# The first mixture's input sums moved into the retention, and its eight experts' products batched

## The diff under test

- The column maximum is kept as a running one. After every four chunks their logits (128 tokens x 4 chunks x 32 slots) are transposed to one 128x128 tile, its rows' maximum is joined with the maximum so far, the exponentials are taken against it, transposed back, and four matmuls sum `d^T x` of the four chunks; VectorE scales the old sum (`part`) by `shrink` and adds the new one. Five groups lie inside the retention, the sixth after it.
- `x` is kept in a ring of six chunks, not for all 24; the freed space makes 11 weight slots of the 8 before. 32 quarters, all eight `w1`, are issued first: 22 with the chunks, 10 behind the last chunk's loads. `w2` of experts 0 and 1 waits for the end of the retention, `w2` of expert `e` >= 2 for the first layer of expert `e - 2`, whose slot it takes; the last comes in quarters.
- All eight first layers accumulate in one PSUM tile: the stationary of expert `e` is the slot inputs with every other expert's slots set to zero. One copy in two halves, eight transposing matmuls, eight masked relus, then all eight second layers accumulate in one PSUM tile, and one copy gives `acc`.
- The normalised row weights and their parts for the routing table (`rows`) are computed after the slot inputs instead of before them.
- The retention's loops are written out (no `Fori`).

```diff
-NS = 8
+NS = 11
+GROUP = 4
+RING = 6
-FIRST = 5
+FIRST = 8
 # SyncE: loads
-                if 2 <= n < FIRST * QUARTERS + 2:
-                    ...
-            first_w2(2); first_w1(3); first_w2(3)
-            for e in range(4, E + 1):
-                    sp.wait_ge(h_ready, e - 3)
-                    first_w1(e)
-                    sp.wait_ge(o_ready, e - 4)
-                    first_w2(e - 1)
+                if n >= 2:
+                    first_quarter(n - 2)
+            for m in range(NT - 2, FIRST * QUARTERS):
+                first_quarter(m)
+            sp.wait_ge(y_ready, NT + 2)
+            sp.wait_ge(qkT_ready, NT)
+            load_w2(w2, 0, FIRST)
+            sp.wait_ge(y_ready, NT + 3)
+            load_w2(w2, 1, FIRST + 1)
+            for e in range(2, E - 1):
+                sp.wait_ge(h_ready, e - 1)
+                load_w2(w2, e, e - 2)
+            sp.wait_ge(h_ready, E - 2)
+            # w2 of the last expert into slot E - 3, in four quarters
 # ScalarE
+            def exp_group(g):
+                act.wait_ge(neg_max_ready, g + 1)
+                if g:
+                    nc.scalar.activation(shrink[g % 2], neg_max[(g - 1) % 2], ACT.Exp, scale=-1.0, bias=neg_max[g % 2])
+                nc.scalar.activation(weightT, psK[:, 0:P], ACT.Exp, bias=neg_max[g % 2], accum_out=group_sum[g % 2]
+                                     ).then_inc(group_exp, 1)
 # VectorE
+            def add_group(g):
+                dve.wait_ge(group_x_ready, g + 1)
+                if g:
+                    dve.wait_ge(group_added, g)
+                    V.scalar_tensor_tensor(part[:, :], part[:, :], shrink[g % 2], psQ[:, :], ALU.mult, ALU.add
+                                           ).then_inc(group_added, 1)
 # TensorE, transposes of q and k of chunk n
+                if n >= GROUP + 4 and n % GROUP == 0:
+                    pe.wait_ge(group_added, n // GROUP - 1)
...
+                if n >= GROUP + 2 and n % GROUP == 2:
+                    pe.wait_ge(group_exp, n // GROUP)
+                if n >= GROUP + 3 and n % GROUP == 3:
+                    pe.wait_ge(weight_copied, n // GROUP)
 # TensorE, sums of a group
+            def sum_x(g):
+                pe.wait_ge(weight_copied, g + 1)
+                pe.wait_ge(x_kept, GROUP * (g + 1) + 1)
+                for r in range(GROUP):
+                    last = mm(psQ[32 * r:32 * r + 32, :], weight[:, r * SL:(r + 1) * SL], ring[(GROUP * g + r) % RING],
+                              start=True, stop=True)
+                last.then_inc(group_x_ready, 1)
 # TensorE, at the end of chunk n
+                if n >= GROUP and n + 1 < NT:
+                    pe.wait_ge(qkT_copied, n + 2)
+                if n >= GROUP and n % GROUP == 0:
+                    transpose_group(n // GROUP - 1)
+                if n >= GROUP and n % GROUP == 1:
+                    transpose_weight(n // GROUP - 1)
+                if n >= GROUP and n % GROUP == 2:
+                    sum_x(n // GROUP - 1)
 # TensorE, experts
+            def first_layer(e):
+                pe.wait_ge(slotT_copied, e + 1)
+                pe.wait_ge(w_in[e], 16 * QUARTERS)
+                for f in range(2):
+                    for j in range(KD):
+                        last = mm(psA[32 * j:32 * j + 32, f * 512:(f + 1) * 512], own_slots[e][:, j * SL:(j + 1) * SL],
+                                  W[:, e * SLOT + j * F + f * 512:e * SLOT + j * F + (f + 1) * 512],
+                                  start=(e == 0), stop=(e == E - 1))
+            for e in range(E):
+                first_layer(e)
+            # transposes of hp, eight masked relus on VectorE (hs[e])
+            for e in range(E):
+                second_layer(e)
```

More of the change, by code:

```diff
@@ L91, in retention_two_mixtures @@
         LT = in_w(P)
+        weightT, weight = in_w(P), in_w(P)
+        ring = [in_w(DM) for _ in range(RING // 2)]
         def rounded(name, base, start, size):
@@ L112, in retention_two_mixtures @@
         stage = rounded("stage", X_at, 3 * F, F)[:, :]
[L113 to L114 removed]
+        hp = X[:, 8 * F:9 * F]
+        hs = [X[:, 9 * F + e * KF * SL:9 * F + (e + 1) * KF * SL] for e in range(E)]
         phis = sb("phis", [P, KD * SL])
@@ L141, in retention_two_mixtures @@
         junk = part
+        own_slots = ([Ed[:, e * KD * SL:(e + 1) * KD * SL] for e in range(6)]
+                     + [part[:, e * KD * SL:(e + 1) * KD * SL] for e in range(2)])
         ss = sb("ss", [P, NT])
@@ L198, in retention_two_mixtures @@
         attention_done = sem("attention_done")
-        w_in = [sem(f"w_in{n}") for n in range(NS)]
+        w_in = [sem(f"w_in{n}") for n in range(WS)]
         w_used = sem("w_used")
@@ L400, in keep_x @@
                 act.wait_ge(x_ready, n + 1)
[L401 to L405, removed]
+                nc.scalar.activation(ring[n % RING], psX, ACT.Copy).then_inc(x_kept, 1)
+            def exp_group(g):
[4 more added lines that the diff above has]
+                                     ).then_inc(group_exp, 1)
@@ L406, in chunk, with copy_weight @@
+            def copy_weight(g):
+                act.wait_ge(weight_ready, g + 1)
+                nc.scalar.activation(weight, psK[:, 0:P], ACT.Copy).then_inc(weight_copied, 1)
+            copy_qkT(1, 0)
+            for n in range(NT):
+                if n:
                     copy_LT(n - 1)
-                if not last:
-                    copy_qkT(n + 2, c + 1)
-                if not first:
+                if n + 1 < NT:
+                    copy_qkT(n + 2, n + 1)
+                if n:
@@ L410, in chunk @@
                     keep_x(n - 1)
                 act.wait_ge(y_ready, n + 4)
-                nc.scalar.activation(xT[c % 2].rearrange("p (jj o) t -> p o jj t", o=2),
+                nc.scalar.activation(xT[n % 2].rearrange("p (jj o) t -> p o jj t", o=2),
                                      y_banks.rearrange("p o (jj t) -> p o jj t", t=P), ACT.Copy).then_inc(xT_copied, 1)
[L415 to L419, removed]
@@ L420, in _ @@
-            for c in range(1, CH):
-                chunk(B - 1, c, last=(c == CH - 1))
+                if n >= GROUP and n % GROUP == 0:
+                    exp_group(n // GROUP - 1)
+                if n >= GROUP and n % GROUP == 1:
+                    copy_weight(n // GROUP - 1)
             copy_LT(NT - 1)
             keep_x(NT - 1)
-            act.wait_ge(col_shifted, 1)
-            nc.scalar.activation(Ed[:, :], Ed[:, :], ACT.Exp).then_inc(col_exp, 1)
+            exp_group(NT // GROUP - 1)
@@ L427, in _ @@
+            copy_weight(NT // GROUP - 1)
+            act.wait_ge(lead_ready, 1)
+            nc.scalar.activation(last_shrink, lead, ACT.Exp).then_inc(lead_exp, 1)
             act.wait_ge(row_shifted, 1)
             nc.scalar.activation(Cw[:, :], Cw[:, :], ACT.Exp).then_inc(row_exp, 1)
[L430 to L436, removed]
+            for f in range(2):
+                if f == 0:
+                    act.wait_ge(h_half, 1)
+                else:
+                    act.wait_ge(h_ready, E)
+                nc.scalar.activation(hp[:, f * 512:(f + 1) * 512], psA[:, f * 512:(f + 1) * 512], ACT.Copy
+                                     ).then_inc(h_copied, 1)
@@ L437, in _ @@
+            for e in range(2):
+                act.wait_ge(cT_ready, e + 1)
+                nc.scalar.activation(cT_all[:, e * 3 * P:(e + 1) * 3 * P], psK[:, 0:3 * P], ACT.Copy
+                                     ).then_inc(cT_all_copied, 1)
             act.wait_ge(emb_root, 1)
@@ L576, in _, with scale_k @@
             pool.wait_ge(consts_in, 16)
-            def scale_k(b, c):
-                pool.wait_ge(k_in[c % 3], 32 * b + 16 * (c // 3 + 1))
+            def scale_k(n):
+                c = n % CH
+                pool.wait_ge(k_in[n % 3], 16 * (n // 3 + 1))
                 fac = const("kf")[:, c * H:(c + 1) * H].unsqueeze(2).broadcast_to([P, H, D])
-                nc.gpsimd.tensor_tensor(ks[c % 2].rearrange("p (h d) -> p h d", h=H),
-                                        qkv[c % 3][1].rearrange("p (h d) -> p h d", h=H), fac, ALU.mult
+                nc.gpsimd.tensor_tensor(ks[n % 2].rearrange("p (h d) -> p h d", h=H),
+                                        qkv[n % 3][1].rearrange("p (h d) -> p h d", h=H), fac, ALU.mult
                                         ).then_inc(ks_ready, 1)
[L585 to L600, removed]
+            scale_k(0)
+            scale_k(1)
+            for n in range(NT - 2):
+                c = n % CH
+                if c < CH - 1:
+                    pool.wait_ge(update_ready, n - n // CH + 1)
+                pool.wait_ge(scores_ready, n + 1)
+                scale_k(n + 2)
             pool.wait_ge(row_parts, 2)
@@ L686, in _ @@
             V = nc.vector
-            V.memset(acc[:, :], 0.0).then_inc(zeros_ready, 1)
+            V.memset(part[:, :], 0.0).then_inc(zeros_ready, 1)
             V.memset(onesn[:, :], 1.0)
@@ L702, in copy_logits, with max_group, sum_group @@
```

(218 more changed lines are left out.)

229 lines of the change are left out of this document (95 added, 134 removed).

## The computation

```python
# retention: y[t] = scale * q[t] . state,  state = gamma * state + k[t] v[t]^T    (B, H, S, D = 4, 8, 768, 64)
x = attn_out.transpose(0, 2, 1, 3).reshape(B * S, H * D)      # 3072 x 512

# first mixture: phi 512 x 32, w1 8 x 512 x 1024, w2 8 x 1024 x 512
logits = x @ phi                                              # 3072 x 32
d = np.exp(logits - logits.max(0, keepdims=True))             # softmax over the 3072 tokens
d /= d.sum(0, keepdims=True) + 1e-09
slot_input = (d.T @ x).reshape(E, S_per_e, D)                 # 8 x 4 x 512
for e in range(E):
    h = np.maximum(slot_input[e] @ w1[e], 0.0)
    slot_out[e] = h @ w2[e]
c = np.exp(logits - logits.max(1, keepdims=True))             # softmax over the 32 slots
c /= c.sum(1, keepdims=True) + 1e-09
out = c @ slot_out.reshape(n_slots, D)
# second mixture: each token to its expert, two layers, times its gate
```

## Baseline

| what | before |
|---|---|
| time, median of 3 runs | 394.05 us |
| the profiled execution: its own time | 391.82 us |
| the profiled execution: span | 389.9 us |
| TensorE matmul busy (share of the span) | 345.1 us (89%) |
| VectorE busy | 143.5 us (37%) |
| ScalarE busy | 135.7 us (35%) |
| GpSimd busy | 109.2 us (28%) |
| moved by DMA | 67.27 MB |

### Profiler output for the unedited kernel

One profiled execution on the slowest core, in us unless ns is written; L12 is line 12 of the kernel. 1 busy time (PEld: TensorE's weight loads), 2 busy tenths in 40 slices (PEclk: granted clock), 3 DMA queues, 4 the chain that ended last, 5 costly groups with the idle time before them and its releaser, 6 DMA issues.

```text
span 389.9 us, 8448 instructions
## 1 busy us (share of the span) xinstructions
PE 345.1 (89%) x3231; PEld 264.3 (68%) x3232; DVE 143.5 (37%) x242; ACT 135.7 (35%) x222; POOL 109.2 (28%) x111
## 2 busy tenths in 40 slices
PE   5999999999999489998974369999999999999990
PEld 4888887888888324453443037888888888888880
DVE  2555546555543562111124999222202222012200
ACT  4444554444454412121210054443422444224300
POOL 4322121223221004000000036645445544453231
PEclk9999999999999978988995588999999999999996
DMA  9999999999993298999940840211111111110110
GB/s 203 243 253 258 259 250 270 254 255 257 265 258 73 82 402 292 407 400 397 392 163 2 297 148 24 74 45 62 62 42 67 40 61 61 40 69 27 58 57 30
DMA packets 94243, 67.27 MB, mean 173 GB/s; under 512 B 77224, under 2 KB 77432, under 8 KB 94208
## 3 DMA queue, kind: packets, MB, share of 16 engines
q1 hardware_dynamic: 90096, 57.25, 52.6%
q0 software_dynamic: 4096, 9.53, 6.8%
q10 hardware_dynamic: 16, 0.02, 0.0%
HBM read 58.91 MB, written 7.88 MB: 171 GB/s over the span
## 4 chain that ended last, share of the span: by engine, by line
PE 80%; DMA 9%; DVE 3%; issue 2%; ACT 1%; POOL 1%; SPq 1%; DVEq 0%; POOLq 0%
PE ps L1306 31%; DMA W<-in_moe_w_dram 8%; PE psAB L1079 6%; PE psAB L1105 6%; PE ps L1042 3%; PE ps L1095 3%; PE ps L1383 3%; PE psAB L1111 3%; PE psAB L1164 3%; PE ps L1197 3%; PE psAB L1297 3%; PE ps L1045 3%; PE ps L1058 3%; PE psAB L1051 2%; PE ps L1141 2%
## 5 line engine op out<-in xcount | busy, mean ns | idle before, releaser
L931 DVE SCALAR_TENSOR_TENSOR h_low<-psAB,h_high 128x1024 fp32r<-128x1024 f32 x24 | 28.3, 1220 | 98.2 <-ACT h_high L493 98.2
L581 POOL TENSOR_TENSOR W<-W,cst 128x512 f32<-128x512 f32 x24 | 28.2, 1175 | 88.2 <-DMA W<-in_k_dram 72.4
L505 ACT ACTIVATE yout<-ps,gates 128x512 f32<-128x512 f32 x24 | 16.6, 690 | 88.0 <-PE ps L1306 86.4
L616 POOL DMA_INDIRECT part<-token_rows,token x24 | 23.2, 967 | 84.5 <-DVE token L887 73.8
L1306 PE MATMUL ps<-w_high,h_high 128*128 x176 | 44.7, 396 | 0.0
L1306 PE MATMUL ps<-w_low,h_high 128*128 x176 | 43.5, 389 | 0.0
L1306 PE MATMUL ps<-w_high,h_low 128*128 x176 | 43.5, 389 | 0.0
L622 POOL DMA_INDIRECT out_dram<-yout,target x24 | 24.3, 1011 | 62.1 <-ACT yout L505 61.5
L709 DVE TENSOR_TENSOR W<-psAB,cst 128x1024 f32<-128x1024 f32 x24 | 29.4, 1225 | 30.3 <-PE psAB L1079 30.3
L1306 PEld LDWEIGHTS ps<-w_high,h_low 128*128 128x128 f32 x176 | 33.0, 188 | 6.9
L1306 PEld LDWEIGHTS ps<-w_low,h_high 128*128 128x128 f32 x176 | 33.0, 188 | 7.0 <-issue 0.2
(11 more groups left out here) (205 smaller groups left out, 468.7 us busy)
## 6 DMA issues: line engine op xcount, KB each, us to landing
W<-in_moe_w_dram SPq DMA_DIRECT2D x11, 2048.0 KB, 19.5
W<-in_moe_w_dram SPq DMA_DIRECT2D x20, 512.0 KB, 5.2
W<-in_q_dram SPq DMA_DIRECT2D x24, 256.0 KB, 5.3
W<-in_k_dram SPq DMA_DIRECT2D x24, 256.0 KB, 6.0
W<-in_v_dram SPq DMA_DIRECT2D x24, 256.0 KB, 6.0
W<-in_moe_w_dram SPq DMA_DIRECT2D x2, 1024.0 KB, 6.2
w_raw<-in_moe_w_dram SPq DMA_DIRECT2D x4, 512.0 KB, 10.0
token_rows<-rows POOLq DMA_DIRECT2D x4, 384.0 KB, 11.2
```

The source lines that it names most:

```text
L581: nc.gpsimd.tensor_tensor(ks[c % 2].rearrange("p (h d) -> p h d", h=H), qkv[c % 3][1].rearrange("p (h d) -> p h d", h=H), fac, ALU.mult).t ...
L616: nc.gpsimd.indirect_dma_start(out=srt[v], out_offset=None, in_=token_rows, in_offset=bass.IndirectOffsetOnAxis(ap=token[:, WT * i + v:WT ...
L931: V.scalar_tensor_tensor(h_low[u][:, part_of], psAB[:, part_of], 0.0, h_high[u][:, part_of].bitcast(fp32), ALU.max, ALU.subtract).then_inc ...
```

## Measured

New time over old: 0.9637, so faster.

The changed kernel takes 380.16 us (median of 10 runs, 379.25 to 382.61) against 394.9 us of the kernel before on the same chips (10 runs, 392.6 to 396.79). The ratio is 0.9637, 95% interval 0.9606 to 0.9668: 3.6% faster, about 14.3 us (the two medians differ by 14.7). The profiled execution has a span of 377.5 us, 12.4 us less than the 389.9 us of before; that trace of before comes from an execution of 391.82 us, quicker than all ten of these, so the traces show some 2 us less gain than the medians.

The account below looks back on a forecast made before the run. Retention was taken as bound by TensorE (5.14 us a chunk), the first mixture by weight loads. `acc` some 19 us earlier, less 3 us for a lower clock, made a net gain of 16.5 us: 377.5 us, between 371.5 and 385.

Parts of the forecast that it names:

- the retention grows, and the gap behind it shrinks by as much: End of retention: five groups add about 7 us, last chunk ends near 136 us, first layers start near 145 against 147.45.
- the gain is in the loads: First mixture: TensorE gains little; earlier weight loads bring the last quarter near 183 us and `acc` some 19 us earlier.
- the first mixture before the change was bound by its weight loads: Kernel before, first mixture: weight loads set its end, the chain ending in a 22.26 us DMA wait, `acc` at 203.9 us.
- when the loads end: Load queue: last `w1` near 134 us, `w2` of experts 0 and 1 by 145, last quarter near 183.
- The ten extra quarters: Load queue in the retention: ten more quarters of weights run from about 121 us.
- from the last load to `acc`: End of first mixture: last quarter lands near 183 us, `acc` is complete near 184.5.
- 3 us more for the routing behind it: Routing behind the first mixture: 3 us taken off the gain for a lower granted clock, as TensorE idles more between loads.
- the way to the slower side, 397 us: Retention: each group holds TensorE up 5 us and the clock falls, adding 30 us, whole about 397 us; slower given 0.03.

## Afterwards

### Why the prediction was right, and where it was wrong

**The main cause.** The time up to the complete `acc` was set by two chains that ended together, and the change shortened both. One is the loads: 33.6 MB of weights, of which 23.1 MB were still to come when the queue stood nearly still from 122 to 136 us (46 GB/s): the free slots were full, and the next load waited 13.2 us for the end of the retention; the last load landed at 201.1 us. The other is TensorE's work on the experts one by one: 50.2 us busy in the 55.9 us from 147.4 to 203.3 us. With 11 slots, a ring of six chunks of `x` and all `w1` first, the queue runs without a break and the last load lands at 191.2 us. With batching TensorE does all first layers in 15.5 us and the transposes once instead of eight times, and waits for the loads at the end. In the changed kernel each half without the other gives little: with the batching kept and the loads held to the end of the retention it took 394.88 us (ratio 0.9982, 0.9944 to 1.0021), the last load landing at 204.0 us and `acc` following at 206.0; with the early loads kept and the experts one by one it took 391.86 us (0.9914, 0.9883 to 0.9945), all loads there by 187.5 us and `acc` only at 202.5. Together they give 380.16 us (0.9637). Not shown is what batching alone would give the kernel of before: with the loads held back they are issued 8.2 us later than there, since the running sums lengthen the retention.

**Right: the forecast time, in part by luck.** 377.5 us (371.5 to 385) was forecast as a gain of 16.5 us; the measured gain is 14.3 us, and 380.16 us lies in the range. Two errors cancel in part. `acc` was forecast at 184.5 us, 19.4 us earlier than before, and came at 193.0, 10.9 us earlier; behind it 3 us were taken off, and 1.5 us were won. The traces show 12.4 us of gain in all, the ratio of the runs 14.3; no trace says where the rest lies.

**Right: the retention grows, and the gap behind it shrinks by as much.** I forecast about 7 us more for the retention and a start of the first layers near 145 us. ScalarE's copy of the last chunk's `y` began 7.9 us later (137.6 us, 129.7 before), and the first layers started at 146.48 us against 147.45. Leaving the five groups out gave back 5.0 us of the retention; the loads then held TensorE up for some of the rest (2.7 us between 60 and 133 us).

**Right by half: the gain is in the loads.** Held back by a wait of 16.5 us at the end of the retention, they cost all of it: `acc` moved from 193.0 to 206.0 us.

**Wrong: the first mixture before the change was bound by its weight loads, and batching has no term in the sum.** This step took the last wait of the chain, 22.26 us for DMA, for the limit of the stage. That wait ended a stage in which TensorE was busy 9.37 of 10 us (170 to 180 us) beside a queue at 398 GB/s: two limits, not one. Had only the loads been moved, this argument would have forecast the same 16.5 us, and 3.4 us came when the experts went one by one. The forecast came out because the change also cut TensorE's work, which the sum took for granted by letting `acc` follow the last quarter after 1.5 us.

**Mis-sized: when the loads end.** This is the term that was off. I had the last `w1` landing near 134 us, `w2` of experts 0 and 1 by 145 and the last quarter near 183; by the trace's marks of when transfers ended they came at 144.2, 154.8 and 191.2 us. The last stretch was right (36 us forecast, 36.4 measured from 154.8 us on); the delay was there at its start. The ten extra quarters were put at 121 us, where the queue of before ran dry. But the queue was full through the retention in both kernels (share 1.10 and 30.0 MB by 120 us before, 1.05 and 29.2 MB after), so the 1 MB more that the change lays there had to come later: the last chunk's `v` landed at 127.6 us (121.6 before), and after 120 us the queue moved 25.8 MB (the sum of its windows), where I had counted 22.0 MB of weights and 1.6 MB of table from 121 us on. TensorE's longer retention is the smaller part: with the groups left out and the chunks done 5.0 us earlier, the last `w1` still landed at 142.4 us and the last load at 189.3.

**Right: from the last load to `acc`.** I allowed 1.5 us, and it was 1.8 (191.2 to 193.0). The chain of waits seems to say otherwise, with 6.34 us of TensorE in one piece ahead of `acc` at a low clock. The changed kernel's instructions of that line on TensorE (start us, us, engine, line, operation, count, idle time before and who ended it) show what is in it:

```profile
170.88 3.64 PE L1243 MATMUL ps<-W 128*32 128x512 f32 x32
179.73 3.64 PE L1243 MATMUL ps<-W 128*32 128x512 f32 x16 [5.20 <-DMA W<-in_moe_w_dram]
185.97 6.31 PE L1243 MATMUL ps<-W 128*32 128x512 f32 x32 [2.60 <-DMA W<-in_moe_w_dram]
191.23 0.14 PEld L1243 LDWEIGHTS ps<-W 128*32 128x32 f32 x4 [1.09 <-DMA W<-in_moe_w_dram]
```

At 170.88 us two second layers (x32) took 3.64 us; at 179.73 us, after an idle stretch, one alone (x16) took as much. The granted clock was 1.00 from 170 to 174 us and 0.50 from 178 to 182 and from 188 to 190 us, that is 2.4 and 1.2 GHz. The Trainium skill, page "TensorE: Matmul & The Clock Gate", section "HAM oscillation — how this bites in real kernels", describes this pattern, compute shorter than the wait for the next weights so that the array is throttled again each time; the trace agrees, with 5.20 us of idle time ahead of a second layer at half clock. Yet here the low clock cost `acc` next to nothing. Behind the slow second layer TensorE still waited 2.60 us for weights, and in the last one it waited for the quarters: the last four matmuls began at 191.23 us, when their quarter was there, and ended at 192.31, 1.08 us later, with the clock back at 1.00 from 191 us on. With the groups left out, where the clock stood at 1.00 from 186 us on, the same four took 1.08 us behind their quarter (189.37 to 190.45).

**Wrong: 3 us more for the routing behind it.** The lower clock was expected there. From `acc` to the load of the second mixture's first expert the changed kernel needed 9.0 us (193.0 to 202.0) against 10.2 us before (203.9 to 214.1): its 48 small matmuls took 1.59 us instead of 2.84, since the clock stood at 0.85 from 196 to 198 us and 1.00 ahead of that, where before it was 0.59 from 206 to 208 us and 0.50 behind that. The clock did fall, but ahead of `acc` (0.67 from 180 to 190 us), where TensorE waited for weights anyway. The same 48 matmuls took 2.84 us in the traces of all three experiments, and with the loads held back the part behind `acc` was 1.6 us longer than in the kernel before. Each is a single execution, so the 1.3 us may be chance.

**Not so: the way to the slower side, 397 us.** It had each group hold TensorE up by 5 us through the new waits in the transposes of q and k. They did not: TensorE was busy 99.0 of the 100 us from 20 to 120 us.

### What to carry to other kernels

A wait at the end of a chain names one limit; the busy share of the other engine in the same stretch says whether a second one stands right behind it. Where both are near 9 tenths, work out where each chain would end with the other taken away, and expect little from a change that moves one alone. And where a queue is at its full rate from the first microsecond, look for the stretch in which it stands still: work put on an engine beside it (here 5 to 8 us of TensorE in the retention) costs little (here 1.9 us of `acc`) if it frees the room that lets the queue go on. When a queue is full ahead of such a hole, whatever is laid in front of it moves the start of the extra loads back; count its bytes from the first microsecond. And look inside a merged piece at the end of a chain before a low clock is blamed for its length.

### What the runs showed of the hardware

- The load queue is full in the retention at a much lower rate than behind it: in the changed kernel 248 GB/s at a DMA share of 1.05 from 20 to 120 us, where q, k and v come along, and 384 GB/s at 1.02 from 130 to 190 us, where it is nearly all weights. The program moves 77,416 packets under 512 B; by their sizes q, k and v make 73,728 of them (18.9 MB in rows of 256 B). The Trainium skill, page "DMA: Bandwidth & Descriptors", section "Why small descriptors are slow (HBM only)", says that each packet and each DMA operation carries a fixed overhead, and puts that of the packet at 27% for 256 B; the trace agrees in direction. That the 256 B rows are the reason was not tried by a run.
- The same eight fp32 matmuls of a second layer (16 entries, four running side by side) took 1.8 us at clock 1.00 and 3.64 us at clock 0.50; one entry went from 592 to 1062 ns. Where each quarter of the weights came 1.3 us after the one before, the half clock did not move the end: the last four matmuls started with their quarter at 191.23 us.
- With the end of the retention 5.0 us earlier, the last load of a full queue landed 1.9 us earlier (189.3 us against 191.2).
